# Experts' h tiles turned by VectorE and through memory instead of by TensorE, in a fused attention, MLP and mixture-of-experts kernel

**Profiler page.** How to read it: one execution, slowest core, us unless ns; L and a number is a source line. 1 busy time by engine, 2 the same in 40 slices (tenths; PEclk the granted TensorE clock), 3 DMA queues, 4 the chain that set the end, 5 groups by cost and what they waited for, 6 DMA issues and landing times. The chain is left out here.

```text
span 986.7 us, 19282 instructions
## 1 busy us (share of the span) xinstructions
PE 969.8 (98%) x5928; PEld 790.3 (80%) x5929; DVE 642.2 (65%) x1095; ACT 584.3 (59%) x1250; POOL 466.2 (47%) x496
## 2 busy tenths in 40 slices
PE   7999999999999999999999999999999999999997
PEld 5787777888888888788888888887888888888886
DVE  4787788867876787687768778864633634536332
ACT  5899778766766776676767767842523424325221
POOL 2696355444564465447445645633333333335332
PEclk8999999999999999999999999999999999999999
DMA  8999613940792097029200121204741511511111
GB/s 295 341 398 380 251 43 125 365 153 1 242 355 87 0 344 253 0 88 351 73 0 32 40 89 43 75 22 147 218 148 47 213 45 45 206 45 42 33 43 37
DMA packets 60191, 141.02 MB, mean 143 GB/s; under 512 B 6695, under 2 KB 12455, under 8 KB 60144
## 3 DMA queue, kind: packets, MB, share of 16 engines
q1 hardware_dynamic: 51120, 119.06, 34.7%
q0 software_dynamic: 8720, 21.31, 7.0%
q10 hardware_dynamic: 304, 0.04, 0.0%
HBM read 68.85 MB, written 72.32 MB: 143 GB/s over the span
## 5 line engine op out<-in xcount | busy, mean ns | idle before, releaser
L533 PE MATMUL PS<-xs,weights 128*128 (+1 forms) x1152 | 280.8, 392 | 0.0
L1512 POOL TENSOR_TENSOR g_lo<-g_sb,g_hi 128x512 fp32r<-128x512 f32 x96 | 124.9, 1301 | 263.8 <-ACT g_hi L1000 263.8
L533 PEld LDWEIGHTS PS<-xs,weights 128*128 128x128 f32 x1152 | 213.7, 188 | 43.9
L692 PE MATMUL PS<-weights,g_hi 128*128 128x512 f32 x768 | 238.0, 391 | 1.5 <-POOL g_lo L1512 0.9
L692 PEld LDWEIGHTS PS<-weights,g_hi 128*128 128x128 f32 x768 | 143.1, 188 | 35.1 <-issue 3.1
L692 PE MATMUL PS<-weights,g_lo 128*128 128x512 f32 x384 | 149.5, 389 | 0.0
L981 ACT ACTIVATE b_ln<-PS,cf 128x512 f32<-128x512 f32 x96 | 66.0, 687 | 130.7 <-PE PS L533 130.4
L567 PE MATMUL PS<-weights,xg_hi 128*128 (+1 forms) x432 | 136.1, 396 | 2.1 <-DVE xg_lo L1169 1.6
L576 PE MATMUL PS<-weights,h_hi 128*128 (+1 forms) x432 | 133.5, 390 | 1.4 <-DVE h_lo L1184 1.4
L1515 POOL TENSOR_TENSOR den<-den,b_r 128x512 f32<-128x512 f32 x96 | 128.0, 1333 | 3.7 <-ACT b_r L1008 3.4
L1220 DVE SCALAR_TENSOR_TENSOR den<-den,b_r 128x512 f32<-128x512 f32 x96 | 66.0, 688 | 76.6 <-POOL den L1515 76.5
(11 more groups left out here) (215 smaller groups left out, 1519.8 us busy)
## 6 DMA issues: line engine op xcount, KB each, us to landing
rows_by_expert<-pad_rows SPq DMA_DIRECT2D x16, 1799.0 KB, 20.9
e_raw<-w_exp SPq DMA_DIRECT2D x34, 512.0 KB, 6.1
qk<-qk_all SPq DMA_DIRECT2D x32, 420.0 KB, 5.9
rows_by_expert<-pad_rows SPq DMA_DIRECT2D x8, 1542.0 KB, 20.7
vw<-v_all SPq DMA_DIRECT2D x32, 384.0 KB, 6.0
rows_by_expert<-pad_rows SPq DMA_DIRECT2D x8, 1285.0 KB, 18.8
w_raw<-w_mlp SPq DMA_DIRECT2D x16, 512.0 KB, 6.2
pad_rows<-rows_by_expert POOLq DMA_DIRECT2D x100, 64.0 KB, 2.2
```

Of the source, the lines that this page charges most:

```text
L533: last = pe.matmul(PS[:, H_BANK + f % 2, :], w[:, wp], rhs, start=k == 0, stop=k == 3 * KT - 1)
L692: last = pe.matmul(PS[:, ACC_BANK + s, :], gp[:, f % 2, s * P:(s + 1) * P], w[:, wp], start=f == 0 and k == 0, stop=f == FT - 1 and k == 2)
L1512: pool.tensor_tensor(g_lo[:, q], g_sb[:], g_hi[:, q].bitcast(F32), ALU.subtract).then_inc(g_lo_done, 1)
```

**Timings so far.**

| | us |
|---|---|
| time, median of 3 runs (lowest, highest) | 985.08 (983.61, 987.68) |
| the profiled execution: its time, its span | 988.54, 986.7 |
| PE busy, DVE busy, ACT busy, POOL busy, in the span | 969.8, 642.2, 584.3, 466.2 |
| waits of PE from 690 us to the end, in all | 3.3 |
| the longest of them, of a second product for `h_lo` | 1.2 |

**Reference program.**

```python
def _moe2_ref(x, w_gate, w1, w2):          # x: 3072 x 512, w1: 8 x 512 x 1024, w2: 8 x 1024 x 512
    logits = x @ w_gate
    expert_idx = np.argmax(logits, axis=1)
    probs = np.exp(logits - logits.max(-1, keepdims=True))
    probs /= probs.sum(-1, keepdims=True) + 1e-09
    gate_w = probs[np.arange(N), expert_idx]
    out = np.zeros((N, D), dtype=np.float32)
    for e in range(E):
        mask = expert_idx == e
        if not mask.any():
            continue
        h = np.maximum(x[mask] @ w1[e], 0.0)
        out[mask] = gate_w[mask, None] * (h @ w2[e])
    return out
```

**Change tried.** VectorE transposes h in 32x32 blocks straight from PSUM into `h_sb` (one instruction for each half); GpSimd stores `h_sb` to a new DRAM tensor and loads it back with four DMAs that place the blocks, into `h_t`. ScalarE's relu then forms `h_hi` in four quarters of 32 tokens, VectorE `h_lo`. ScalarE, not VectorE, scales y by the gate, which GpSimd copies. TensorE does the first product of t+2 ahead of the second product of t. The split of an expert's weights is parted into four chunks before and four behind the other work of the round. The tile before the last has h buffers of its own (`aside`). SyncE starts a weight chunk's load only when the one before it has landed. The diff, cut to its core:

```diff
+    h_dram = nc.dram_tensor("h_by_quadrant", [TMAX, P, EF], F32, kind="Internal").ap()
...
+            h2_hi = sb("h2_hi", [P, EKT, P], F32R, ph)
+            h2_lo = sb("h2_lo", [P, EKT, P], F32R, ph)
+            h_t = sb("h_t", [P, 4, 2, 4, 32], F32, ph)
...
         def y_bank(t):
-            return 6 if isinstance(t, int) and t == 1 else 5
+            return 6 if isinstance(t, int) and t == 0 else 5
...
@@ -512,7 +524,12 @@
                 with sp.Fori(2, experts) as k:
                     e = load_sched(sp, R_EXP, k, 0, E - 1)
                     for c in range(WCH):
-                        sp.wait_ge(e_lo_done, upto(e_lo_done, k * WCH + (c + 1 - WCH)))
+                        parted = sp.snap(upto(e_lo_done, k * WCH + (c + 1 - WCH)), min_val=1, max_val=E * WCH)
+                        landed = sp.snap(k * 16 + 16 if c else k * 16, min_val=32, max_val=16 * E)
+                        sp.wait_ge(eraw_in[c - 1], landed)
+                        sp.sem_inc(load_go, 1)
+                        sp.wait_ge(e_lo_done, parted)
+                        sp.sem_inc(load_go, 1)
                         sp.dma_start(e_chunk(c), w_exp[bass.ds(e, 1), c].rearrange("o p n -> (o p) n")).then_inc(eraw_in[c], 16)
 
 
...
@@ -581,11 +598,12 @@
 
                 order, off = load_sched(pe, R_ORD, t, 1, E), load_sched(pe, R_OFF, t, 0, WCH)
                 pe.wait_ge(xg_lo_done, t * 2 + 1)
-                pe.wait_ge(relu_done, t)
+                pe.wait_ge(h_turned, t * 2 - 5)
                 pe.wait_ge(e_lo_done, upto(e_lo_done, order * WCH - WCH // 2))
                 half_product(off, 0, range(0, 6))
                 pe.wait_ge(xg_lo_done, t * 2 + 2)
-                half_product(off, 0, range(6, 12))
+                half_product(off, 0, range(6, 12)).then_inc(half_done, 1)
+                pe.wait_ge(h_turned, t * 2 - 4)
                 half_product(off, 1).then_inc(w1e_done, 1)
 
             pe.wait_ge(setup_pool, 2)
@@ -812,47 +830,29 @@
             pe.wait_ge(xg_lo_done, 5)
             half_product(0, 0, range(0, 6))
             pe.wait_ge(xg_lo_done, 6)
-            half_product(0, 0, range(6, 12))
-            half_product(0, 1).then_inc(w1e_done, 1)
+            half_product(0, 0, range(6, 12)).then_inc(half_done, 1)
+            half_product(0, 1, range(0, 6))
             transpose_x(3)
-            second_product(1, 0, range(6, EKT)).then_inc(w2e_done, 1)
-
+            half_product(0, 1, range(6, 12)).then_inc(w1e_done, 1)
+            second_product(1, 0, range(6, 7))
             pe.wait_ge(sched_ready, 1)
+            first_product(3)
+            second_product(1, 0, range(7, EKT)).then_inc(w2e_done, 1)
+
+            def finish_tile(t, aside=False):
+
+                order, off = load_sched(pe, R_ORD, t, 1, E), load_sched(pe, R_OFF, t, 0, WCH)
+                pe.wait_ge(y_done, upto(y_done, t))
+                pe.wait_ge(e_lo_done, upto(e_lo_done, order * WCH))
+                pe.wait_ge(h_lo_done, upto(h_lo_done, t * 2 + 2))
+                second_product(t, off, aside=aside).then_inc(w2e_done, 1)
+
             before_last, last_tile = tiles_less(pe, 2), tiles_less(pe, 1)
             with pe.Fori(2, before_last) as t:
-
-                pe.wait_ge(relu_done, t + 1)
-                pe.wait_ge(h_lo_done, upto(h_lo_done, t * 2))
-                transpose_h(t)
-                first_product(t + 1)
-                order, off = load_sched(pe, R_ORD, t, 1, E), load_sched(pe, R_OFF, t, 0, WCH)
-                pe.wait_ge(h_lo_done, upto(h_lo_done, t * 2 + 2))
-                pe.wait_ge(y_done, upto(y_done, t))
-                pe.wait_ge(e_lo_done, upto(e_lo_done, order * WCH))
-                second_product(t, off).then_inc(w2e_done, 1)
-
-            t = before_last
-            pe.wait_ge(relu_done, t + 1)
-            pe.wait_ge(h_lo_done, upto(h_lo_done, t * 2))
-            transpose_h(t)
-            first_product(last_tile)
-            order, off = load_sched(pe, R_ORD, t, 1, E), load_sched(pe, R_OFF, t, 0, WCH)
-            pe.wait_ge(h_lo_done, upto(h_lo_done, t * 2 + 2))
-            pe.wait_ge(y_done, upto(y_done, t))
-            pe.wait_ge(e_lo_done, upto(e_lo_done, order * WCH))
-            second_product(t, off).then_inc(w2e_done, 1)
-
-            t = last_tile
-            pe.wait_ge(relu_done, t + 1)
-            pe.wait_ge(h_lo_done, upto(h_lo_done, t * 2))
-            transpose_h(t)
-            order, off = load_sched(pe, R_ORD, t, 1, E), load_sched(pe, R_OFF, t, 0, WCH)
-            pe.wait_ge(y_done, upto(y_done, t))
-            pe.wait_ge(e_lo_done, upto(e_lo_done, order * WCH))
-            pe.wait_ge(h_lo_done, upto(h_lo_done, t * 2 + 1))
-            second_product(t, off, range(0, 4))
-            pe.wait_ge(h_lo_done, upto(h_lo_done, t * 2 + 2))
-            second_product(t, off, range(4, EKT)).then_inc(w2e_done, 1)
+                first_product(t + 2)
+                finish_tile(t)
+            finish_tile(before_last, True)
+            finish_tile(last_tile)
 
 
         @block.scalar
@@ -934,17 +934,31 @@
                     act.wait_ge(tx_done, t * 2 + 2)
                     act.activation(xg_hi[:].rearrange("p k t -> p (k t)"), PS[:, x_halves(t)[0], :], ACT.Copy).then_inc(xg_hi_done, 2)
                     return
+                if not isinstance(t, int) or t > 2:
+                    act.wait_ge(w1e_done, t)
                 for c in range(2):
                     act.wait_ge(tx_done, t * 2 + (c + 1))
                     act.activation(xg_hi[:, 2 * c:2 * c + 2].rearrange("p k t -> p (k t)"),
                                    x_half(t, c), ACT.Copy).then_inc(xg_hi_done, 1)
 
-            def upper_h(t):
-                hi = h_tiles(t)[0]
+            def upper_h(t, landed=None, aside=False):
+                hi = h_tiles(t, aside)[0]
+                if not early_tile(t):
+                    act.wait_ge(h_in, landed if landed is not None else t * 64 - 64)
+                    for i in range(4):
+                        tokens = slice(32 * i, 32 * i + 32)
+                        act.activation(hi[:, :, tokens], h_t[:, i].rearrange("p c k b -> p (c k) b"), ACT.Relu).then_inc(h_hi_done, 1)
+                    return
                 for c in range(2):
                     act.wait_ge(th_done, t * 2 + (c + 1))
                     act.activation(hi[:, 4 * c:4 * c + 4].rearrange("p k t -> p (k t)"), PS[:, h_banks(t)[c], :],
-                                   ACT.Copy).then_inc(h_hi_done, 1)
+                                   ACT.Copy).then_inc(h_hi_done, 2)
+
+            def finish(t):
+
+                act.wait_ge(w2e_done, upto(w2e_done, t + 1))
+                act.wait_ge(idx_s_copied, t + 1)
+                act.activation(y_sb[:], PS[:, y_bank(t), :], ACT.Copy, scale=gate_s[:]).then_inc(y_done, 1)
 
             def relu(t):
                 act.wait_ge(w1e_done, t + 1)
@@ -1033,22 +1047,44 @@
             act.activation(all_ex[:], all_sh[:], ACT.Exp).then_inc(last_exp, 1)
             relu(1)
             upper_h(1)
+            finish(0)
             upper_x(2)
-            relu(2)
             upper_x(3)
 
-            act.wait_ge(sched_ready, 1)
-            last_tile = tiles_less(act, 1)
-            with act.Fori(2, last_tile) as t:
+            def halves(t):
+
+                upper_x(t + 2)
                 act.wait_ge(w2e_done, upto(w2e_done, t))
                 upper_h(t)
+                finish(t - 1)
+
+            def halves_aside(t):
+
+                upper_h(t, landed, True)
+                finish(third_last)
+
+            def split_and(t, halves):
+
                 nxt = load_sched(act, R_SPLIT, t, 0, E - 1)
                 with act.If(nxt > 0):
-                    split_expert(nxt)
-                relu(t + 1)
-                upper_x(t + 2)
-            act.wait_ge(w2e_done, upto(w2e_done, last_tile))
-            upper_h(last_tile)
+                    act.wait_ge(w1e_done, t)
+                    split_expert(nxt, range(0, KT))
+                    halves(t)
+                    split_expert(nxt, range(KT, WCH))
+                with act.Else():
+                    halves(t)
+
+            act.wait_ge(sched_ready, 1)
+            third_last, before_last, last_tile = (tiles_less(act, n) for n in (3, 2, 1))
+            landed, last_landed = third_last * 64, before_last * 64
+            with act.Fori(2, before_last) as t:
+                split_and(t, halves)
+            split_and(before_last, halves_aside)
+            upper_h(last_tile, last_landed)
+            finish(before_last)
+            act.wait_ge(w2e_done, upto(w2e_done, last_tile + 1))
+            act.wait_ge(idx_s_copied, last_tile + 1)
+            act.activation(y_sb[:], PS[:, 5, :], ACT.Copy, scale=gate_s[:]).then_inc(last_y, 1)
 
 
         @block.vector
...
@@ -1173,27 +1209,39 @@
 
             def turn_x(t):
 
+                dve.wait_ge(xg_lo_done, t * 2)
                 dve.wait_ge(rows_in, t * ROWS_IN - (EARLY_X - 1) * ROWS_IN)
```

(140 more changed lines are left out.)

**Outcome.** Run time went up by 1.4%.

The changed kernel took 999.54 us (median of 4 runs, 998.34 to 1002.57) beside 986.38 us for the kernel before in the same session: 1.0141 times as long, 95% interval 1.011 to 1.0173 (the two medians alone give 1.013). The forecast was 971 us, faster; the kernel became slower by about 13 us.

The account below looks back on a forecast made before the run. TensorE was taken to bound the kernel: 985.1 - 21.8 (transposes) - 1.2 (wait before the last tile) + 6 (splits) + 2 (start) + 1 (end) = 971 us, range 962 to 982.

Parts of the forecast that it names:

- TensorE bounds the kernel: Where the change acts, a tile costs TensorE 11.77 us: two products of about 5.46 us and 0.87 us of transposes.
- 21.8 us of transposes: Tiles 2 to 26: taking the eight transposes of h off TensorE removes 25 x 0.87 = 21.8 us.
- h's trip through memory: In the loop, h has about 22 us from the end of its first product to its second, so the trip should be hidden.
- some 10 us in series, just under 10.9: GpSimd's round: read 2.4, send and landing 3.6, copies and metadata 0.8, row loads 3.0 us, within a 10.9 us period.
- the 3.6 forecast: In GpSimd's round, send and landing together were put at 3.6 us.
- The landing of the scattered y: GpSimd's indirect store was taken as 1.03 us long and 2.78 us to landing.
- The term of the sum for a split of an expert's weights: In four splitting tiles, VectorE does four 1.2 us chunks before turning x and h; TensorE waits about 1.5 us each, 6 us.
- 1 us, for h's trip: At the end, the last h has only 10.9 us between products and its trip needs about 11: 1 us lost.
- The strongest way to a slower kernel: GpSimd's round, lengthened by semaphore waits and slow landings of h, sets a 12.2 us period; ends at about 996 us.
- a chance as small as 0.07: The chance given to the whole kernel becoming slower; faster by over 0.5% got 0.87, within 0.5% got 0.06.

Follow-up runs that it names:

- the fastest kernel: Kernel with ScalarE issuing h's transfers, chunks between x and h, bank 6, h loads last; y's landing wait moved behind the row fetch: 972.99 us, ratio 0.9871.

**Why the prediction was wrong.**

The prediction was 971 us; the kernel took 999.5, 1.4% more than before.

That TensorE bounds the kernel, and that 21.8 us of transposes would leave its path, was right: its busy time fell by 14.6 us, net of four products that ran slowly. That h's trip through memory of some 22 us would be hidden was right as well: TensorE waited once for h in the loop, 2.0 us at its start.

The step that failed is the one that put GpSimd's round, all that it does for one tile, at "some 10 us in series, just under 10.9", and took that for room. Measured, the round took 11.0 us where all was quiet, 11.5 to 14.1 us where expert weights were loading, and 12.0 us in the mean. Three things were wrong with the sum. The gaps between the parts, 1.8 us of them, were left out, 1.2 us alone where GpSimd reads the schedule before the row loads; they made 9.8 us into 11.0, though scatter and landing, 3.0 us, took less than the 3.6 forecast. The landing of the scattered y was taken at 2.78 us from a quiet stretch of the trace, and took 4.1 us in the median beside the loads. And a wait was put at nothing: the store of h stands for VectorE's turn of h, which comes behind the turn of x, which comes behind the landing of the rows that GpSimd itself fetches. Beside the loads the rows landed 4.1 us after the last load's start, not 2.0, and this wait came to 26.4 us in 12 rounds, more than the 20.7 us for the landing of y. GpSimd fetches the rows, so TensorE waited for x: 17.3 us in 13 waits. With the store and the loads of h issued by ScalarE instead, nearly all rounds without a split took 10.9 us. No run has the turn of h ahead of the turn of x, so what that wait alone costs is not shown.

Two of TensorE's waits for x, 2.64 and 1.48 us, belong to neither load nor split: they come behind the two pauses of 2.7 us that GpSimd made between row loads. What these pauses are stays open.

The term of the sum for a split of an expert's weights, 1.5 us each, stood for more than the changed kernel shows directly: TensorE's waits right behind the four splits were 1.06, 1.00, 0 and 0.97 us. But the order it priced, four chunks on VectorE ahead of the turns of x and h, is a limit of its own: with h's transfers on ScalarE, TensorE waited 3.7 to 3.8 us behind the last three splits, and the next product took 7.4 to 8.6 us instead of 5.6. In the changed kernel as it was, this hid behind GpSimd's round, and GpSimd's round behind this: moving the wait for y's landing behind the row loads alone gave 1003.1 us, moving the four chunks between the work on x and on h alone gave 1005.6 us, both gave 988.6 us (ratios to the kernel before 1.019, 1.023 and 1.006, with the change as it was at 1.014). So the main cause of the loss is the pair: a GpSimd round with no slack, and a split ahead of the turns, which by turns hold up x. TensorE's waits rose from 3.5 to 23.8 us, nearly all that the transposes had given. Undoing both brought back about 8 of the 14 us and not all, since y then came late.

A third cost was not in the sum at all: behind four of its five waits of over 2 us TensorE's granted clock fell. The four products there took 7.25 to 7.39 us instead of 5.6, 6.9 us in all. At the end the forecast had 1 us, for h's trip, but the tile before the last waited 3.15 us, and the last one 1.20 us, for a PSUM bank whose y waited for a landing on GpSimd; and from the last matmul to the end of the span it took 8.5 us instead of 4.3. What fills those last microseconds after the last landing no run settles: it stays open.

The strongest way to a slower kernel had been named: GpSimd's round taking over the period, at about 996 us. It had the mean round at 12.2 us, and 12.0 was measured. What it blamed, late landings of h, was not it: GpSimd waited for such a landing once, 1.4 us. It was given too little weight: a sum of 10 us against 10.9, made of parts of which one was read off in a quiet stretch, doesn't support a chance as small as 0.07.

That bytes through memory cost the time, the plain rival, is not the main cause: with the same transfers but almost no bytes of h in them the kernel took 989.9 us, still not faster than before (ratio 1.0038). They cost about 10 of the 28 us by which the forecast missed. The part of the change that makes SyncE load one chunk after another was not judged in the prediction; with loads started freely as before the kernel took 1016.1 us, so it had saved some 15 to 17.

The idea itself was sound. With h's store and loads on ScalarE, its loads behind the last chunks, the first chunks between x and h, the wait for y's landing behind the row loads and a second PSUM bank at the end, the kernel took 973.0 us, 0.9871 times the kernel before (0.9829 to 0.9913).

**What to carry to other kernels.**

When work is taken off the bounding engine, add up each helper's round again, gaps, landings and waits for other helpers included, at the durations of the busiest stretch of the trace and not of a quiet one; count a round within a microsecond of the new period as the new bound. Where two helpers can each hold up the same input, undo both before judging either: here neither cure alone gained anything (ratios 1.019 and 1.023 after 1.014), and both together gave 1.006. In a round with extra work for VectorE, put what the bounding engine needs next ahead of it, and the rest into the idle time that the trace shows.

**What the runs showed of the hardware.**

A wait on TensorE cost more than itself. Behind waits of 2.02, 2.17, 2.64 and 3.15 us the granted clock of the next stretches fell (0.72 from 785 to 790 us) and the product took 7.25 to 7.4 us where it takes 5.6; with h's transfers on ScalarE a wait of 3.78 us was followed by 0.50 from 915 to 920 us and a product of 8.5 us; 0.50 of full speed is the 1.2 GHz level. It is not a matter of the wait's length alone: in the same trace a wait of 2.66 us was followed by a product of 5.7 us, and in another kernel one of 1.79 us by a product of 7.35 us.

GpSimd sometimes stood still while VectorE split weights. In the kernel before, its copy of the index, 0.20 us elsewhere, once took 6.02 us, to 904.59; VectorE was in the split of seven chunks until 903.86 us and then in the split of x. It is not so each time: the three other copies of the index that fell into a split took 0.66, 0.80 and 0.80 us. GpSimd's timeline of the kernel before:

```profile
898.57 6.02 POOL L1535 CAST idx_s<-meta 128x1 uint32 x1
```

VectorE's, at the same time:

```profile
895.83 8.03 DVE L1301 TENSOR_TENSOR weights<-e_raw,weights 128x1024 f32 x7
```

In the fastest kernel the scatter of y, 1.04 us elsewhere, took 6.2 us in three of the four rounds with a split (1.04 us in the fourth), as in this line of GpSimd's timeline:

```profile
887.90 6.18 POOL L1641 DMA_INDIRECT out<-y_sb,idx_s  x1 [5.34 <-ACT y_sb L962]
```

Loads that GpSimd issued beside a split were not stretched: in the changed kernel the four of h took 2.37 us at 898.46 us, inside a split, and 2.38 us at 945.21 us, outside one. The Trainium skill has a rule for this, in "SBUF — State Buffer", section "SBUF: two separate sides": VectorE and GpSimd share a pair of ports under an exclusive lock, held for a whole instruction, which a VectorE instruction with two SBUF inputs takes against a GpSimd operation that reads SBUF. The traces agree as to who stood still: the split has two SBUF inputs, and the copy and the scatter read SBUF. As to how long, one instruction of the split is 1.2 us, which the copies of 0.66 to 0.80 us fit and the 6 us do not; what held GpSimd across several instructions no run here shows.

GpSimd's two pauses of 2.7 us came at the same two row loads in each of the seven kernels in which it issues the transfers of h, 2.68 to 2.73 us long, with full bytes or few, with expert loads paced or free. The kernel before, with fewer transfers on GpSimd, has no such pause between its row loads. No run tells what they are.
